# The bucket mask of a hashed attention, taken into the score matmuls through one-hot bucket rows

### Which function is being tuned?

```python
q_bits = (np.einsum('bhsd,dk->bhsk', q, proj) > 0).astype(np.int64)
k_bits = (np.einsum('bhsd,dk->bhsk', k, proj) > 0).astype(np.int64)
q_bucket = np.sum(q_bits * powers, axis=-1)
k_bucket = np.sum(k_bits * powers, axis=-1)
mask = q_bucket[:, :, :, None] == k_bucket[:, :, None, :]
scores = scale * np.matmul(q, k.transpose(0, 1, 3, 2))
scores = np.where(mask, scores, -1000000000.0)
scores = scores - np.max(scores, axis=-1, keepdims=True)
attn = np.exp(scores)
attn = attn / (np.sum(attn, axis=-1, keepdims=True) + 1e-09)
return np.matmul(attn, v).astype(np.float32)
```

### What was edited?

The mask comes out of the second score matmul. The kernel before multiplies `Qs` by `KL` over 128 rows; the kernel after multiplies a new tile `Q2` by `KL`, where rows 0 to 63 hold the high part of q and the low part of k, and rows 64 to 127 hold buckets: `Q2` has 0 in the row of the query's own bucket and 1 in the others, `KL` has -2^100 in the row of the key's bucket and 0 in the others. Their product adds -2^100 to each score whose buckets differ. The product of the two low parts is dropped. `one_hot` (VectorE, twice a head) makes these rows out of `rows`, the spread bucket numbers of both queries and keys, which come by the same way through DRAM as `kb` did, and for the first two heads by transposes. `masked_scores` becomes `maximum`, one operation from PSUM that writes a result nobody reads (`negated`) and the row's extreme. The exponential reads the scores in PSUM, so the score banks come free only with the exponential: TensorE's step waits for `exp_done` where it waited for `masked`. GpSimd makes one more high part (`Q2`, 64 rows) and the low part of k over 64 rows in place of 128.

```diff
-        Sm = [put(f"Sm{s}", [P, S], F32) for s in range(2)]
+        Q2 = [put(f"Q2{s}", [P, S], F32R) for s in range(2)]
-        kb = [put(f"kb{s}", [P, S], BF16) for s in range(2)]
-        mask = [put(f"mask{s}", [P, S], BF16) for s in range(3)]
+        rows = [put(f"rows{s}", [P, 2 * S], BF16) for s in range(2)]
+        negated = put("negated", [P, S], BF16)
...
@@ SyncE, spread_row
-                sp.wait_ge(buckets, 2 * (hh + 1))
-                sp.dma_start(bucket_rows[bass.ds(hh, 1), :].rearrange("a (p t) -> p (a t)", p=P),
-                             kb_col[:, s, :]).then_inc(row_out, 16)
+                sp.wait_ge(buckets, hh + 1)
+                sp.dma_start(code_rows[bass.ds(hh, 1), :].rearrange("a (p n) -> p (a n)", p=P),
+                             cols[:, s, :, :].rearrange("p a t -> p (a t)")).then_inc(row_out, 16)
...
+                sp.wait_ge(coded, 2 * (hh - 1))
+                sp.dma_start(rows[s][D:P, :], code_rows[bass.ds(hh, 1), :].to_broadcast([P - D, 2 * S])).then_inc(row_in, 16)
...
@@ GpSimd, split_qk
                     hi_of(KH[s][:, :], k_raw[s][:, :], head_split)
-                    pool.wait_ge(head_split, n + 2)
+                    hi_of(Q2[s][0:D, :], q_raw[s][0:D, :], head_split)
+                    pool.wait_ge(head_split, n + 3)
                     lo_of(Qs[s][D:P, :], q_raw[s][D:P, :], Qs[s][D:P, :], head_split)
-                    lo_of(KL[s][:, :], k_raw[s][:, :], KH[s][:, :], head_split)
+                    lo_of(KL[s][0:D, :], k_raw[s][0:D, :], KH[s][0:D, :], head_split)
...
@@ TensorE, scores and steps
-                    last = nc.tensor.matmul(dst, q, KL[s][:, c * C:(c + 1) * C], start=False, stop=True)
+                    last = nc.tensor.matmul(dst, Q2[s][:, tok], KL[s][:, c * C:(c + 1) * C], start=False, stop=True)
...
-                        pe.wait_ge(masked, g0 + n + 1)
-                        scores(g0 + n + 2, (n + 2) % TILES)
+                        pe.wait_ge(exp_done, g0 + n + 1)
+                        scores((n + 2) % TILES, hh0 + (n + 2) // T)
...
@@ ScalarE
-                act.wait_ge(masked, g + 1)
-                nc.scalar.activation(Pe[n % 2][:, :], Sm[n % 2][:, :], ACT.Exp, bias=neg_max[:, n:n + 1],
-                                     scale=-1.0, accum_out=sums[:, n:n + 1]).then_inc(exp_done, 1)
+                act.wait_ge(maxed, g + 1)
+                nc.scalar.activation(Pe[n % 2][:, :].rearrange("p (c n) -> p c n", c=2),
+                                     bank[:, 2 * (n % 2):2 * (n % 2) + 2, 0:C], ACT.Exp, bias=neg_max[:, n:n + 1],
+                                     scale=SCALE, accum_out=sums[:, n:n + 1]).then_inc(exp_done, 1)
...
             def copy_buckets(s):
-                act.wait_ge(kb_mm, s + 1)
-                nc.scalar.activation(kb[s][:, :].rearrange("q (p t) -> q t p", t=T),
-                                     misc16[:, 0:S].rearrange("q (t p) -> q t p", t=T), ACT.Copy).then_inc(kb_copied, 1)
+                for a, of in ((1, misc16), (0, o16)):
+                    act.wait_ge(kb_mm, 2 * s + 2 - a)
+                    nc.scalar.activation(rows[s][D:P, a * S:(a + 1) * S], of[D:P, 0:S], ACT.Copy).then_inc(kb_copied, 1)
...
@@ VectorE
-                nc.vector.tensor_scalar(mask[n % 3][:, :], kb[s][:, :], qb[:, s, t:t + 1], UNMATCHED,
-                                        ALU.not_equal, ALU.mult).then_inc(mask_made, 1)
+            def one_hot(hh, s, copied=False):
...
+                    both = rows[s][D:P, :].rearrange("j (p a t) -> j a p t", a=2, t=T)
+                    q = both[:, 0].rearrange("j p t -> j t p")
+                    k = both[:, 1]
+                dve.wait_ge(scores_ready, SCORES_START + T * (hh - 1))
...
+                nc.vector.tensor_scalar(noh, q, own[D:P, :], 1.0, ALU.not_equal, ALU.mult).then_inc(coded, 1)
+                nc.vector.tensor_scalar(KL[s][D:P, :].rearrange("j (p t) -> j p t", t=T), k, own[D:P, :], UNMATCHED,
+                                        ALU.is_equal, ALU.mult).then_inc(coded, 1)
...
-                nc.vector.tensor_tensor_reduce(halves(Sm[n % 2][:, :]), bank[:, 2 * (n % 2):2 * (n % 2) + 2, 0:C],
-                                               halves(mask[n % 3][:, :]), -SCALE, 3.0e38, ALU.add, ALU.min,
-                                               neg_max[:, n:n + 1]).then_inc(masked, 1)
+                nc.vector.tensor_scalar(halves(negated[:, :]), bank[:, 2 * (n % 2):2 * (n % 2) + 2, 0:C],
+                                        -SCALE, 3.0e38, ALU.mult, ALU.min,
+                                        accum_out=neg_max[:, n:n + 1]).then_inc(maxed, 1)
...
@@ VectorE, steps
-                    dve.wait_ge(exp_done, g0 + n + 1)
                     if n + 2 < TILES or not last:
-                        masked_scores(g0 + n + 2, (n + 2) % TILES)
+                        maximum(g0 + n + 2, (n + 2) % TILES)
...
-                    if n + 4 < TILES or not last:
-                        dve.wait_ge(masked, g0 + n + 2)
-                        make_mask(g0 + n + 4, (n + 4) % TILES, hh0 + (n + 4) // T,
-                                  copied=2 if first and n + 4 == T else None)
+                    if n % T == 2 and coding:
+                        one_hot(hh0 + n // T + 1, (n // T + 1) % 2, copied=first)
```

More of the change, by code:

```diff
@@ L194, in bucket_attention_mlp_kernel @@
         scores_ready = sem("scores_ready")
-        mask_made = sem("mask_made")
-        masked = sem("masked")
+        coded = sem("coded")
+        maxed = sem("maxed")
         exp_done = sem("exp_done")
@@ L224, in bucket_attention_mlp_kernel @@
         AV_START = 2 * START
+        ROW_START = 16
         SCORES_START = 2 * T
@@ L472, in three, with scores @@
                 return nc.tensor.matmul(dst, a_lo, b_hi, start=False, stop=last)
-            def scores(g, n):
+            def scores(n, hh):
                 s, t = n // T, n % T
                 if t == 0:
-                    pe.wait_ge(head_split, g + 4)
+                    pe.wait_ge(head_split, 7 * hh + 5)
+                    pe.wait_ge(coded, 2 * (hh + 1))
+                tok = slice(t * P, (t + 1) * P)
                 for c in range(2):
                     dst = bank[:, 2 * (n % 2) + c, 0:C]
-                    q = Qs[s][:, t * P:(t + 1) * P]
-                    nc.tensor.matmul(dst, q, KH[s][:, c * C:(c + 1) * C], start=True, stop=False)
-                    last = nc.tensor.matmul(dst, q, KL[s][:, c * C:(c + 1) * C], start=False, stop=True)
+                    nc.tensor.matmul(dst, Qs[s][:, tok], KH[s][:, c * C:(c + 1) * C], start=True, stop=False)
+                    last = nc.tensor.matmul(dst, Q2[s][:, tok], KL[s][:, c * C:(c + 1) * C], start=False, stop=True)
                 last.then_inc(scores_ready, 1)
@@ L497, in spread_buckets @@
             def spread_buckets(hh, s):
[L499 to L503, removed]
+                pe.wait_ge(buckets, hh + 1)
+                for a, to in ((1, misc16), (0, o16)):
+                    for t in range(T):
+                        last = nc.tensor.transpose(to[:, t * P:(t + 1) * P],
+                                                   cols[:, s, a, t:t + 1].to_broadcast([P, P]), ident16[:, :])
+                    last.then_inc(kb_mm, 1)
             def transposes(g, n):
@@ L751, in _ @@
             for n in range(2):
-                scores(n, n)
+                scores(n, 0)
             steps(0, range(1), False, first=True)
-            pe.wait_ge(kb_copied, 1)
+            pe.wait_ge(kb_copied, 2)
             hash_planes(1, range(T))
@@ L928, in weigh_bits, with maximum @@
+            def maximum(g, n, first=False):
+                dve.wait_ge(scores_ready, SCORES_START + g + 1)
+                if not first:
+                    dve.wait_ge(maxed, g)
+                    passed(dve)
+                nc.vector.tensor_scalar(halves(negated[:, :]), bank[:, 2 * (n % 2):2 * (n % 2) + 2, 0:C],
+                                        -SCALE, 3.0e38, ALU.mult, ALU.min,
+                                        accum_out=neg_max[:, n:n + 1]).then_inc(maxed, 1)
             def weigh_bits(hh):
@@ L955, in inverse, with steps @@
                 nc.vector.reciprocal(rden[:, c % 2, :], den[:, c % 2, :]).then_inc(rden_done, 1)
-            def steps(pair, which, hashed, last=False, first=False):
+            def steps(pair, which, hashed, coding=True, last=False, first=False):
                 g0, cc0, hh0 = TILES * pair, 4 * pair, 2 * pair
                 for n in which:
-                    dve.wait_ge(exp_done, g0 + n + 1)
                     if n + 2 < TILES or not last:
-                        masked_scores(g0 + n + 2, (n + 2) % TILES)
+                        maximum(g0 + n + 2, (n + 2) % TILES)
                     c = n // HC - 1
@@ L1126, in _ @@
             dve.wait_ge(first_k_split, 1)
-            nc.vector.tensor_tensor(KL[0][:, :], k_raw[0][:, :], f32(KH[0][:, :]), ALU.subtract).then_inc(first_k_split, 1)
-            for n in range(2):
```

(13 more changed lines are left out.)

70 lines of the change are left out of this document (39 added, 31 removed).

### Where does the old version spend its time?

How to read it: one execution, slowest core, us unless ns; L and a number is a source line. 1 busy time by engine, 2 the same in 40 slices (tenths; PEclk the granted TensorE clock), 3 DMA queues, 4 the chain that set the end, 5 groups by cost and what they waited for, 6 DMA issues and landing times.

```text
span 754.2 us, 11919 instructions
## 1 busy us (share of the span) xinstructions
PE 713.5 (95%) x3852; PEld 654.8 (87%) x3852; DVE 396.6 (53%) x860; ACT 309.5 (41%) x683; POOL 293.3 (39%) x295
## 2 busy tenths in 40 slices
PE   5998989888888888999999999999999999999998
PEld 5888888888888887889989999999899989999997
DVE  4699898897889789744445111111552462111113
ACT  4677677776667668834123111111232132111110
POOL 5666665565534344160002454444300004544451
PEclk9999999999999999999999999999999999999999
DMA  6454344344325241021000211211300001122112
GB/s 207 110 119 110 97 110 97 89 107 106 112 81 86 81 84 22 4 75 29 1 0 1 84 56 56 83 56 28 139 29 1 1 0 57 56 56 82 57 56 84
DMA packets 21546, 51.07 MB, mean 68 GB/s; under 512 B 4496, under 2 KB 8464, under 8 KB 21520
## 3 DMA queue, kind: packets, MB, share of 16 engines
q1 hardware_dynamic: 20176, 45.23, 22.8%
q0 software_dynamic: 1344, 5.51, 2.2%
HBM read 47.56 MB, written 3.17 MB: 67 GB/s over the span
## 4 chain that ended last, share of the span: by engine, by line
PE 82%; DVE 9%; issue 6%; ACT 2%; DVEq 1%; DMA 0%; SPq 0%
PE bank L686 12%; PE bank L712 11%; PE bank L470 7%; PE bank L472 7%; PE bank L471 7%; PE bank L512 6%; PE bank L691 6%; PE bank L716 6%; PE bank L492 5%; PE bank L524 3%; PE bank L482 3%; PE bank L483 3%; DVE PTl L946 3%; PE bank L526 3%; DVE Sm L924 3%
## 5 line engine op out<-in xcount | busy, mean ns | idle before, releaser
L1056 DVE SCALAR_TENSOR_TENSOR Hl<-bank,Hh 128x384 fp32r<-128x384 f32 x64 | 35.7, 558 | 208.6 <-ACT Hh L842 208.5
L350 POOL TENSOR_SCALAR W1h<-w_raw 128x512 fp32r<-128x512 f32 x32 | 19.9, 623 | 279.1 <-PE bank L691 215.3
L842 ACT ACTIVATE Hh<-bank 128x384 fp32r<-128x384 f32 x64 | 31.5, 492 | 216.1 <-PE bank L691 216.1
L512 PE MATMUL bank<-cst,Pe 128*128 128x128 f32 x576 | 90.5, 293 | 28.2 <-DVE PTl L946 28.0
L512 PEld LDWEIGHTS bank<-cst,Pe 128*128 128x128 f32 x576 | 70.8, 149 | 45.6 <-DVE PTl L946 32.3
L924 DVE CUSTOM_DVE_ANT_0 Sm<-bank,mask 128x768 f32<-128x768 f32 x96 | 91.2, 950 | 35.7 <-PE bank L483 31.1
L770 ACT ACTIVATE PTh<-bank 128x384 fp32r<-128x384 f32 x192 | 87.0, 495 | 50.8 <-PE bank L512 48.8
L775 ACT ACTIVATE Pe<-Sm,neg_max 128x768 f32<-128x768 f32 x96 | 90.5, 942 | 30.2 <-DVE neg_max L924 29.1
L946 DVE TENSOR_TENSOR PTl<-bank,PTh 128x384 fp32r<-128x384 f32 x192 | 97.8, 547 | 3.9 <-ACT PTh L770 3.3
L686 PE MATMUL bank<-XNh,W1l 128*128 128x384 f32 x256 | 86.9, 340 | 0.0
L686 PE MATMUL bank<-XNh,W1h 128*128 128x384 f32 x256 | 86.7, 339 | 0.0
(11 more groups left out here) (117 smaller groups left out, 1459.1 us busy)
## 6 DMA issues: line engine op xcount, KB each, us to landing
w_raw<-w_ch SPq DMA_DIRECT2D x32, 512.0 KB, 3.6
qk_raw<-qkT SPq DMA_DIRECT2D x16, 384.0 KB, 5.5
q_raw<-qqT SPq DMA_DIRECT2D x16, 384.0 KB, 5.4
k_raw<-kkT SPq DMA_DIRECT2D x16, 384.0 KB, 5.9
v_raw<-v SPq DMA_DIRECT2D x16, 192.0 KB, 5.0
out<-X SPq DMA_DIRECT2D x12, 256.0 KB, 2.1
kb<-bucket_rows SPq DMA_DIRECT2D x14, 192.0 KB, 5.0
w_raw<-w_spT POOLq DMA_DIRECT2D x6, 384.0 KB, 3.3
```

What stands on the lines that cost most here:

```text
L512: last = nc.tensor.transpose(bank[:, PT_BANK + j, r * P:(r + 1) * P], Pe[n % 2][:, k * P:(k + 1) * P], ident)
```

### What were the times without the change?

| | |
|---|---|
| median of 3 runs | 756.15 us (756.0 to 756.94) |
| the profiled execution's own time | 756.29 us |
| its span, first to last instruction | 754.2 us |
| TensorE busy | 713.5 us (95%) |
| VectorE busy | 396.6 us (53%) |
| ScalarE busy | 309.5 us (41%) |
| GpSimd busy | 293.3 us (39%) |
| mean granted TensorE clock | 0.979 |

### What was expected?

Attention was bound by TensorE and VectorE, both near full, with a 2.35 us stall a head. TensorE 16.05 + 0.18 + 1.33 + 0.2 clock gave 17.75 against 19.36; with start and tail -20.9, hence 735 us, range 727 to 742.

### What happened to the run time?

New time over old: 0.9646, so faster.

The kernel after takes 729.66 us (median of 4 runs, 728.81 to 730.16), the kernel before 756.28 in the same comparison. The ratio is 0.9646, 95% interval 0.9629 to 0.9662: 3.5% faster. The forecast was 735, the likeliest case's own range 727 to 742. The profiled execution took 729.23 us and has a span of 727.0.

What follows compares the result with a forecast made beforehand.

Steps and rivals of the forecast that it cites:

- the old stall: Kernel before, heads 1 to 13: transposes wait for line 946 after VectorE is held up twice by GpSimd; 2.35 us.
- The first delay: Step 3: one-hot rows delay the maximum, so tile 3's low part is late for the transposes; 0.18 us a head.
- The second stall: Later in the head: line 950 held until GpSimd's first subtraction ends, so line 946 and the transposes wait; 1.33 us.
- The clock: Half clock behind the stall, expected more seldom with a shorter stall; a fifth of 0.95 kept, 0.2 us a head.
- Head 14: The head without hash products but with the stall: from 17.4 to 15.2 us, a saving of 2.2.
- The start: Before head 1: first maximum and exponential 0.5 later, first transposes +1.6, second spread gives back 0.6; +1.0 us.
- The last head: From about 14.0 us to 13.6, set by TensorE once the masks are gone: a saving of 0.4.
- the signs that the prediction named: Spacing 17.5 to 18, VectorE near 13.5, line 950's successor 1.5 to 1.7, transposes' wait 1.3, one-hot rows 0.6, maximum 0.95.
- The slow strided read: Rival: the query's one-hot rows cost 2.76 us, not 0.6, delaying step 4's transposes by 1.75; 752 us, 2 in 10.
- the case that both rows are slow: Rival: the key's one-hot rows also cost 2.76 us, stalling step 4 by 3.9; slower, 777 us, 1 in 10.
- The new wait: Scores of tile n+2 wait for exponential n: forecast free; rival 0.7 a head plus unrecovered clock, about 751, 1 in 10.
- Line 950 slips past: Rival: line 950 misses GpSimd's subtraction by a margin of 0.3 us, leaving no stall; 715 us, 2 in 10.

Runs made afterwards that it cites:

- the best version: Kernel after with the one-hot rows at the end of step 1 of a head and line 973 left out: 713.84 us, ratio 0.9442.
- experiment 4: Kernel after with an operation of the mask's form and size, result unread, put back into each VectorE step: 769.1 us, ratio 1.0183.
- 1: Kernel after without line 973, which adds 1e-9 to the denominators; the reciprocal reads the sums directly: 718.03 us, ratio 0.9484.
- experiment 2: Kernel before without line 950, the same addition of 1e-9 to the denominators: 735.75 us, ratio 0.9725.
- experiment 7: Kernel after with the one-hot rows reading their 16-bit source in one run instead of in 24-byte steps: 729.27 us, ratio 0.9628.
- experiment 3: Kernel before with TensorE waiting for the exponential, not the masked scores, before the scores of tile n+2: 757.69 us, ratio 1.0013.
- experiment 8: Kernel after with GpSimd's new high part (Q2) behind the two subtractions instead of ahead of them: 719.16 us, ratio 0.9499.
- the same move: One-hot rows moved into step 2, ahead of the low part, in the kernel after: 734.92 us; with line 973 also left out: 715.71 us.

### Why was the prediction right, point by point?

**The bound and the floor: right, near enough.** A head needs 16.05 us of TensorE by the prediction; the best version runs at 15.90.

**The stall's cause: right, and shown from both sides.** Putting the mask's load back restores the stall (experiment 4), and taking line 950 or 973 out takes its share away in both kernels (1 and 2). The forecast that the change leaves line 973 colliding with the first subtraction came true. So did the one that the maximum would not be held: beside GpSimd's subtractions or not, its 96 times lie between 0.92 and 0.96 us.

**The terms of the sum, per head.** The prediction took 2.35 for the old stall, which is what the weight loads waited. Counted as it counts the new one, 0.71 behind the scores at 209.34, it is 2.18. The first delay was to be 0.18. From the scores of step 3 to those of step 5 the kernel after takes 5.03 (155.62 - 150.59), where the forecast had 4.65 and the kernel before 4.47; so it is 0.56. The query's row is why: it takes 0.98 where I put 0.6. With a row of 0.62 (experiment 7) the delay is 0.19, as forecast. The second stall was to be 1.33 and is 0.74: the subtraction ended at 7.99 behind step 3, not 8.21, since GpSimd's high parts run 0.8 apart once no mask gets between them, and the later step 6 hides the rest. The prediction added the two delays up as if each were its own; experiment 7 shows that one is the other's remainder (0.19 and 1.09 there). Together they are 1.30 in place of 1.51, and the rest of the head is 15.89 in place of 16.05. The clock was to cost 0.2 and costs nothing. So 17.19 and not 17.75, which in 12 periods is 6.7 us.

**The rest.** Head 14 gained 1.6, not 2.2. The start gained 0.7 by head 1, where I had it lose 1.0. The first exponential came at 16.12, 1.2 later than before (0.5 forecast), and the gain is therefore made between there and head 1; a good part of it is the clock. The granted clock of the kernel before is 0.50 from 33 to 36 us, which costs 1.5 of the 1.9 us at most, and that of the kernel after is 1.00 there; the copies and masks were not separated. The last head was to gain 0.4 and lost 1.1. The query's row at 269.33, in front of it, takes 1.66 beside the split of v, and the scores wait 0.69 for the key's row; that head has no hash products to fill the time.

**What was luck.** The total is within 0.7%, but partly because misses cancel: the heads and the start came out 6.7 and 1.7 us better than forecast, head 14 and the last head 0.6 and 1.5 worse, and a query's row that was 0.4 too long cost nothing, being waited for anyway. Of the signs that the prediction named, only three came out as said: the maximum's 0.95, line 973 ending with a GpSimd subtraction, and the longer wait in step 6. The spacing is 17.19 and not 17.5 to 18, VectorE is busy for 14.45 and not 13.5, line 973 takes 0.99 and not 1.5 to 1.7, the transposes wait 0.57 and not 1.3, and the one-hot rows take 1.05 and 0.91 and not 0.6.

**The step most worth correcting is the clock.** Of the 2.17 us a head, 0.96 is the half clock that no longer follows the stall (19.36 less the 18.40 of a full-clock head), and 1.2 is the rest, for the most part the shorter stall. The prediction kept a fifth of the clock's cost for waits of 1.33; experiment 2 has no half clock in heads 1 to 13 with waits of about 1.2, and the kernel before has it behind two in three of its waits of 2.03.

**The rivals.** The slow strided read is refuted: the trace agrees with the direction of the rule on 16-byte lines in the Trainium skill, page "SBUF — State Buffer", in its part on cachelines, but the stride adds only 0.32 to 0.37 us to the query's row, while ScalarE's strided write of the earlier trace rows took 2.76 and the plain copy that replaces it takes 0.80 for half the partitions. With it falls the case that both rows are slow. The new wait costs about 1 us (experiment 3), near the forecast's nothing. "Line 950 slips past" did not happen in the kernel after. The margin there was 0.88 (157.61 behind 156.73), three times the 0.3 that I saw; but experiment 8 made it happen from the other side of the subtraction, and it was worth 10.5 us.

### What carries over to other kernels?

When a tiny operation shows an odd duration, look at what GpSimd runs beside it: here one that takes 0.17 us set back the whole pipeline by 0.8, and removing or reordering it gained 11.6 us, or 10.5. Price a move on VectorE by its phase against GpSimd's long operations, not by its length: the same move cost 5 us with the collision in place and gained 2 without. And as long as the collision sets the pace, don't judge an edit ahead of it by the time: a row shorter by 0.36 us changed nothing (experiment 7). Where a wait of TensorE is about 2 us and repeats, look for a half clock behind it and count it as part of its price, since it about doubled the price here.

### What did the runs show that I had not expected?

- The price of a stall through the clock did not shrink in proportion: behind waits of about 1.2 heads 1 to 13 ran at full clock throughout, behind waits of 2.03 two heads in three got 0.50 for about 3.4 us. The length of one wait doesn't decide it alone: in its start the kernel before got 0.50 from 33 us on, and the last wait of its transposes before that was 1.36, at 28.33.
- Two operations that hold each other up can both lengthen: a part of v of 0.51 us took 0.93, and a one-hot row of 0.65 took 0.87, in the same stretch; the maximum, which reads PSUM and writes an accumulator out, was never lengthened.
- Moving an operation to a place where its engine was idle can slow the kernel, by 5 us here, because it shifts a third engine's phase by 0.4 us.
- A write of 16-bit elements in 12-byte steps on ScalarE took 2.76 us for 768 elements, a read in 24-byte steps on VectorE 0.94 against 0.62 in one run, and one in stretches of six elements with gaps of six about 0.6, no more than in one run.
